# A delta-rule attention stage, reordered and unrolled: six chunks in flight, one q scale per token, and operations moved between VectorE, ScalarE and GpSimd

**Profile.** How to read it: one execution, slowest core, us unless ns; L and a number is a source line. 1 busy time by engine, 2 the same in 40 slices (tenths; PEclk the granted TensorE clock), 3 DMA queues, 4 the chain that set the end, 5 groups by cost and what they waited for, 6 DMA issues and landing times.

```text
span 1055.9 us, 27611 instructions
## 1 busy us (share of the span) xinstructions
PE 895.9 (85%) x10771; PEld 831.3 (79%) x10771; DVE 687.3 (65%) x1057; ACT 516.8 (49%) x889; POOL 520.5 (49%) x440
## 2 busy tenths in 40 slices
PE   2687878777777878767989989898999999999998
PEld 1576767666666767657979979798999999999998
DVE  6799999899989999879692672925533333333331
ACT  3587878678777878755341331414422322322320
POOL 4778787778778787437461341614322222222210
PEclk9899999999999999999999999999999999999999
DMA  8011111121211123013102020024110110110000
GB/s 291 3 39 48 47 54 43 35 62 33 62 35 61 34 62 107 17 69 115 58 15 76 0 89 0 15 97 146 57 46 16 30 45 15 30 45 15 30 23 23
DMA packets 36908, 55.13 MB, mean 52 GB/s; under 512 B 6464, under 2 KB 33344, under 8 KB 36800
## 3 DMA queue, kind: packets, MB, share of 16 engines
q1 hardware_dynamic: 36800, 53.59, 15.7%
HBM read 39.42 MB, written 14.16 MB: 51 GB/s over the span
## 4 chain that ended last, share of the span: by engine, by line
PE 38%; issue 22%; DVE 18%; POOL 17%; ACT 3%; DMA 0%; POOLq 0%; DVEq 0%; SPq 0%; ACTq 0%
PE bank L829 11%; PE bank L831 11%; PE bank L830 11%; POOL alo L1769 5%; DVE r L1256 3%; POOL nat L1760 3%; POOL beta_mask L1744 3%; POOL ksq L1739 2%; POOL ub_t L1776 1%; DVE turns L1252 1%; POOL nat L1763 1%; DVE r L1254 1%; DVE turns L1250 1%; DVE z L1264 1%; DVE wfull L1051 1%
## 5 line engine op out<-in xcount | busy, mean ns | idle before, releaser
L1694 ACT ACTIVATE h_hi<-bank 128x384 fp32r<-128x384 f32 x96 | 47.3, 492 | 147.9 <-PE bank L831 147.9
L1769 POOL TENSOR_TENSOR alo<-wfull,ahi 128x512 f16<-128x512 f32 x96 | 111.4, 1164 | 8.3 <-ACT ahi L1433 7.6
L1067 DVE TENSOR_TENSOR zt<-bank,const 128x512 f16<-128x512 f32 x144 | 98.9, 687 | 23.3 <-PE bank L647 21.1
L1382 DVE SCALAR_TENSOR_TENSOR h_lo<-bank,h_hi 128x384 fp32r<-128x384 f32 x96 | 53.3, 557 | 93.2 <-ACT h_hi L1694 93.2
L1433 ACT ACTIVATE trit<-bank 128x512 f16<-128x512 f32 x144 | 85.6, 594 | 32.5 <-PE bank L676 29.1
L829 PE MATMUL bank<-wtok,z 128*128 128x384 f32 x288 | 97.9, 340 | 2.7 <-DVE z L1264 2.6
L829 PE MATMUL bank<-xn_hi,w_hi 128*128 128x384 f32 x288 | 96.4, 335 | 3.6 <-issue 2.5
L830 PE MATMUL bank<-wtok,z 128*128 128x384 f32 x288 | 97.0, 337 | 0.0
L831 PE MATMUL bank<-wtok,z 128*128 128x384 f32 x288 | 96.9, 337 | 0.0
L831 PE MATMUL bank<-h_hi,w_lo 128*128 128x384 f32 x288 | 96.3, 334 | 0.0
L829 PE MATMUL bank<-h_hi,w_hi 128*128 128x384 f32 x288 | 96.3, 334 | 0.0
(11 more groups left out here) (173 smaller groups left out, 2868.7 us busy)
## 6 DMA issues: line engine op xcount, KB each, us to landing
kq<-k_tokens SPq DMA_DIRECT2D x24, 192.0 KB, 2.5
kq<-q_tokens SPq DMA_DIRECT2D x24, 192.0 KB, 2.5
vall<-v_tokens SPq DMA_DIRECT2D x4, 1152.0 KB, 11.8
vraw<-v_tokens SPq DMA_DIRECT2D x24, 192.0 KB, 3.4
x_attention<-y_t SPq DMA_DIRECT2D x24, 192.0 KB, 1.9
xn<-x_attention SPq DMA_DIRECT2D x4, 1152.0 KB, 5.9
x_second<-ut SPq DMA_DIRECT2D x24, 192.0 KB, 1.9
x<-x_second SPq DMA_DIRECT2D x8, 576.0 KB, 4.2
```

What stands on the lines that cost most here:

```text
L1067: v.tensor_tensor(first_half(zt[lv], lv), compact(bank_z, lv), mask, ALU.mult).then_inc(z_sb, 1)
L1382: v.scalar_tensor_tensor(h_lo[:, f, :], banks[2 + f % 3][:, 0:TB], 0.0, h_hi[:, f, :].bitcast(F32), ALU.max, ALU.subtract).then_inc(hlo_ok, 1)
L1694: a_.activation(h_hi[:, f, :], banks[2 + f % 3][:, 0:TB], ACT.Relu).then_inc(hhi_ok, 1)
L1769: g_.tensor_tensor(alo[o % RING][part], wfull[u % 2][:, :, :], ahi[o % RING][part], ALU.subtract)\
```

**Starting point.**

| quantity | value |
|---|---|
| median of three runs | 1057.99 us |
| the profiled execution, time and span | 1057.72 us, 1055.9 us |
| TensorE matmul busy | 895.9 us (85%) |
| TensorE weight load busy | 831.3 us (79%) |
| VectorE busy | 687.3 us (65%) |
| ScalarE busy | 516.8 us (49%) |
| GpSimd busy | 520.5 us (49%) |
| first and last start of an eviction into y_t (24 in all) | 67.0 us, 482.3 us |
| mean granted TensorE clock, share of full speed | 0.985 |

**Reference program.**

```python
k_n = k / (norm(k, axis=-1) + 1e-6)
state = zeros((B, H, D, D))
for t in range(S):
    y[:, :, t] = einsum('bhd,bhde->bhe', q[:, :, t], state)
    v_old = einsum('bhde,bhd->bhe', state, k_n[:, :, t])
    state = state + beta[:, :, t] * einsum('bhd,bhe->bhde', k_n[:, :, t], v[:, :, t] - v_old)

# second stage, x = y as (B, S, 384)
theta = x @ w_theta
yr = einsum('ts,bsd->btd', w_tok_r, x * cos(theta))
yi = einsum('ts,bsd->btd', w_tok_i, x * sin(theta))
u = x + yr + yi
x = u + relu(u @ w_ch)

# third stage
xn = layer_norm(x) * g_ln
out = x + relu(xn @ w_ch1) @ w_ch2
```

**Patch.** The rolled loop becomes one flat sequence of slots for all 24 chunks, with a new order on each engine. A slot g now holds the scaling's first half of chunk g + 5, its second half of g + 4, the prep of g + 3, the levels of g + 2, the solve of g + 1 and the outputs of g; the first slot is -5. The scale of q is one per token where it was one per token and head. The eviction of y moves from VectorE to ScalarE. The low half of the state moves from VectorE, and the scaling of v from ScalarE, to GpSimd. The transposed q is evicted by VectorE instead of ScalarE. The pair step (`tt1`) works on odd columns alone, after a copy of the even columns of the identity. The halves of k and q lie in one tile of five parts for each head, so that the second order of the halves of k shares the low half with the first. The beta of all chunks is loaded in one transfer. In the diff, lines of TensorE's old order, which stand above, are left out.

```diff
     STEPS = B * NCH
     RING = 3
     LEVELS = 6
+    K_PARTS = (0, 64)
+    Q_PARTS = 192
+    NAT = 320
     TB = HD
     NB = B * S // TB
...
@@ -120,9 +123,8 @@
         d16 = sba("d16", [P, HD], F16)
         u_t = sba("u_t", [P, HD], F32)
         ident4096 = sba("ident4096", [P, P], F16)
-        beta = [sba(f"beta{i}", [P, H], F32) for i in range(NCH)]
-        norms = [sba(f"norms{i}", [P, 2 * H], F32) for i in range(NCH)]
-        fy = sba("fy", [P, H], F32)
+        beta = sba("beta", [P, STEPS, H], F32)
+        fy = sba("fy", [P, 1], F32)
         vmax = sba("vmax", [P, 8], F32)
         end_a("z")
 
@@ -131,7 +133,7 @@
             if i != i_last:
                 inverse_buffers(i)
 
-        nat = [sba(f"nat{i}", [P, 3, H, P], F16) for i in range(NCH)]
+        nat = [sba(f"nat{i}", [P, H, NAT], F16) for i in range(NCH)]
         wfull = [sba(f"wfull{i}", [P, 4, P], F32) for i in range(2)]
         ksq = sba("ksq", [P, H, D], F32)
         vraw = [sba("vraw0", [P, HD], F32)]
...
+        def do(op, n, *args):
+            if 0 <= n < STEPS:
+                op(n // NCH, n % NCH, *args)
+
+        def solve(op, n, *args):
+
+            if n < LAST:
+                do(op, n, *args)
 
         def head(t, h):
             return t[:, h * D:(h + 1) * D]
 
+        FIRST, LAST = -5, STEPS - 1
         bank_tr = [banks[0], banks[1]]
         bank_z, bank_t, bank_tt = banks[2], banks[3], banks[4]
...
 
             def transposes(b, o, a):
 
+                wait(pe, nat_hi, b, NCH, o + 1)
+                wait(pe, nat_hi2, b, NCH, o + 1)
+                wait(pe, nat_lo, b, NCH, o + 1)
                 if a == 0:
-                    wait(pe, nat_hi, b, 2 * NCH, 2 * o + 2)
-                    wait(pe, nat_lo, b, 2 * NCH, 2 * o + 2)
                     wait(pe, w_ok, b, 4 * NCH, 4 * o)
                 else:
                     wait(pe, t1_sb, b, NCH, o)
                 tb = bank_tr[a][:, :].bitcast(F16)
+                c = K_PARTS[a]
                 for h in range(H):
-                    x = nc.tensor.transpose(tb[:, h * P:(h + 1) * P], nat[o % NCH][:, a, h, :], ident16[:, :])
-                x.then_inc(tr_mm, 1)
+                    x = nc.tensor.transpose(tb[:, h * P:(h + 1) * P], nat[o % NCH][:, h, c:c + P], ident16[:, :])
+                x.then_inc(tr_mm[a], 1)
 
             def transpose_q(b, o):
-                wait(pe, stk_sb, b, 3 * NCH, 3 * o + 1)
+                wait(pe, stk_sb[0], b, NCH, o + 1)
                 tb = bank_tr[0][:, :].bitcast(F16)
                 for h in range(H):
-                    x = nc.tensor.transpose(tb[:, h * P:(h + 1) * P], nat[o % NCH][:, 2, h, :], ident16[:, :])
-                x.then_inc(tr_mm, 1)
+                    x = nc.tensor.transpose(tb[:, h * P:(h + 1) * P], nat[o % NCH][:, h, Q_PARTS:Q_PARTS + P],
+                                            ident16[:, :])
+                x.then_inc(tr_mm[2], 1)
 
             def gram(b, o, u):
 
                 i = o % RING
                 if u == 0:
-                    wait(pe, stk_sb, b, 3 * NCH, 3 * o + 2)
+                    wait(pe, stk_sb[0], b, NCH, o + 1)
+                    wait(pe, stk_sb[1], b, NCH, o + 1)
                 elif u == 1:
-                    wait(pe, stk_sb, b, 3 * NCH, 3 * o + 3)
+                    wait(pe, stk_sb[2], b, NCH, o + 1)
                 else:
                     wait(pe, w_ok, b, 4 * NCH, 4 * o + u - 1)
...
@@ -654,7 +646,7 @@
                 i = o % RING
                 wait(pe, z_sb, b, 6 * NCH, 6 * o + lv + 1)
                 if lv == 0:
-                    wait(pe, tt1_ok, b, 2 * NCH, 2 * o + 2)
+                    wait(pe, tt1_ok, b, 3 * NCH, 3 * o + 3)
                 wait(pe, tt_sb, b, 6 * NCH, 6 * o + lv)
                 wait_t(b, o, lv)
                 dst, src = compact(bank_t, lv), first_half(zt[lv], lv)
@@ -667,8 +659,9 @@
 
             def level_tt(b, o, lv):
 
-                if lv == LEVELS - 1:
-                    wait(pe, z_sb, b, 6 * NCH, 6 * o + lv + 1)
+                wait(pe, z_sb, b, 6 * NCH, 6 * o + lv + 1)
+                if lv == 0:
+                    wait(pe, tt1_ok, b, 3 * NCH, 3 * o + 3)
                 wait(pe, tt_sb, b, 6 * NCH, 6 * o + lv)
                 dst, src = compact(bank_tt, lv), second_half(trit[o % RING], lv)
                 mm(dst, ident16[:, :], src, start=True, stop=False)
...
+            def emit(g):
+                solve(from_state, g + 1, 0, bank_r[0])
+                do(level_tt, g + 2, 0)
+                do(level_z, g + 2, 1)
+                do(transpose_q, g + 3)
+                solve(outputs, g)
+                do(level_t, g + 2, 1)
+                solve(first_solution, g + 1)
+                do(level_tt, g + 2, 1)
+                do(level_z, g + 2, 2)
+                solve(residual, g + 1)
+                do(gram, g + 3, 0)
+                do(level_t, g + 2, 2)
+                solve(correction, g + 1)
+                do(level_tt, g + 2, 2)
+                do(level_z, g + 2, 3)
+                do(gram, g + 3, 1)
+                do(gram, g + 3, 2)
+                do(level_t, g + 2, 3)
+                do(level_tt, g + 2, 3)
+                do(gram, g + 3, 3)
+                do(level_z, g + 2, 4)
+                solve(from_state, g + 1, 2, bank_y)
+                solve(new_state, g + 1)
+                do(level_t, g + 2, 4)
+                do(level_tt, g + 2, 4)
+                do(t1_transpose, g + 3)
+                do(level_z, g + 2, 5)
+                do(transposes, g + 4, 0)
+                do(level_z, g + 3, 0)
+                do(level_tt, g + 2, 5)
+                do(transposes, g + 4, 1)
+                do(level_t, g + 3, 0)
+
+            pe.wait_ge(consts16, 3)
+            for g in range(FIRST, LAST):
+                emit(g)
...
@@ -1023,23 +990,32 @@
             pe_scale = 2.0**-12
 
             def sums(b, o):
-                i = o % RING
+
                 wait(dve, ksq_ok, b, NCH, o + 1)
-                wait(dve, knq_ok, b, NCH, o)
+                wait(dve, sqrt_ok, b, NCH, o)
                 v.tensor_reduce(ksum[:, :], ksq[:, :, :], AX.X, ALU.add).then_inc(sums_ok, 1)
-                v.tensor_reduce(norms[o % NCH][:, H:2 * H], kq[i][:, 1, :].rearrange("p (h d) -> p h d", h=H), AX.X, ALU.max,
-                                apply_absolute_value=True).then_inc(sums_ok, 1)
+
+            def largest_q(b, o):
+                wait(dve, ksq_ok, b, NCH, o + 1)
+                v.tensor_reduce(norms[o % NCH][:, 2 * H:2 * H + 1], kq[o % RING][:, 1, :], AX.X, ALU.max,
+                                apply_absolute_value=True).then_inc(maxq_ok, 1)
 
             def norm(b, o):
 
                 i = o % NCH
                 wait(dve, sqrt_ok, b, NCH, o + 1)
-                wait(dve, sums_ok, b, 2 * NCH, 2 * o + 2)
+                wait(dve, knq_ok, b, NCH, o)
+                wait(dve, maxq_ok, b, NCH, o + 1)
                 v.tensor_scalar(norms[i][:, 0:H], norms[i][:, 0:H], 1e-6 / KS, None, ALU.add).then_inc(norm_ok, 1)
-                v.tensor_scalar(norms[i][:, H:2 * H], norms[i][:, H:2 * H], TINY, 1.0 / KS, ALU.max, ALU.mult)\
-                    .then_inc(norm_ok, 1)
+                v.tensor_scalar(norms[i][:, H:2 * H], norms[i][:, 2 * H:2 * H + 1].to_broadcast([P, H]), TINY, 1.0 / KS,
+                                ALU.max, ALU.mult).then_inc(norm_ok, 1)
                 wait(dve, norm_ok, b, 3 * NCH, 3 * o + 2)
-                v.reciprocal(rnorms[:, :], norms[i][:, :]).then_inc(norm_ok, 1)
+                v.reciprocal(rnorms[:, :], norms[i][:, 0:2 * H]).then_inc(norm_ok, 1)
+
+            def stack_q(b, o):
+                wait(dve, tr_mm[2], b, NCH, o + 1)
+                v.tensor_copy(stk[o % RING][:, 2, :, :].rearrange("p h t -> p (h t)"), bank_tr[0][:, :].bitcast(F16))\
+                    .then_inc(stk_sb[2], 1)
 
             def masked(b, o, u):
                 wait(dve, gram_mm, b, 4 * NCH, 4 * o + u + 1)
@@ -1053,12 +1029,15 @@
             def tt1(b, o):
 
                 i = o % RING
+                even, odd = (x[:, :, :].rearrange("p h (k two) -> p h k two", two=2)[:, :, :, e] for x, e in
+                             ((trit[i], 0), (trit[i], 1)))
+                a_odd = ahi[i][:, 0, :, :].rearrange("p h (k two) -> p h k two", two=2)[:, :, :, 1]
+                ident_even, ident_odd = (ident16[:, e::2] for e in range(2))
                 wait(dve, ahi_ok, b, 4 * NCH, 4 * o + 2)
-                v.tensor_tensor(trit[i][:, :, :], ahi[i][:, 0, :, :], over_heads(tt1_mask16[:, :], H), ALU.mult)\
-                    .then_inc(tt1_ok, 1)
-                wait(dve, tt1_ok, b, 2 * NCH, 2 * o + 1)
-                v.tensor_tensor(trit[i][:, :, :], trit[i][:, :, :], over_heads(ident16[:, :], H), ALU.add)\
-                    .then_inc(tt1_ok, 1)
+                v.tensor_copy(even, over_heads(ident_even, H)).then_inc(tt1_ok, 1)
```

(264 more changed lines are left out.)

178 lines of the change are left out of this document (4 added, 174 removed).

**Outcome.** Run time went up by 5.3%.

The changed kernel takes 1114.88 us (median of four runs, 1114.41 to 1115.07) against 1058.74 us before: a ratio of 1.0526, with a 95% interval of 1.0496 to 1.0557. It is 56 us slower.

What follows compares the result with a forecast made beforehand. VectorE was taken to bound the chunked recurrence; 1.65 us net plus 0.4 from the halts, about 2.05 a chunk, counted as 1.5 over 22 chunks (33 us), less 6 us for the added slot, gave 1031 us, range 1006 to 1054.

Steps and rivals of the forecast that it cites:

- The step that failed: Pair step on VectorE: from 1.23 + 1.29 us to three operations on 512 columns, at most 0.68 each; 0.47 us a chunk saved.
- What left VectorE: Per chunk VectorE loses the state's low half (1.02 us), the eviction of y (0.56) and 0.97 of the y factor.
- the evicted q: VectorE gains the eviction of the transposed q, 1024 columns, at most 2 x 0.68 = 1.37 us a chunk.
- the forecast 1.5: Gain per chunk in the recurrence: three quarters of about 2.05 us, counted as 1.5 us over 22 chunks, 33 us.
- The halts of TensorE's weight load: Two unexplained halts of about 4 us; if the loop's turn causes them, unrolling removes 8.2 us over 20 chunks, 0.4 a chunk.
- The longer lead-in: The longer pipeline adds one partly filled leading slot, put at 6 us.
- The rival named, GpSimd as the bound by its added work: GpSimd, holding the state's low half, bounds the recurrence: 18.6 us a chunk for 18.0, 1078 us; slower by over 1%: 0.08.

**Why the prediction was wrong.**

The forecast was 1031 us (range 1006 to 1054), faster; measured were 1114.88 us, slower by 5.3%. The main cause is the narrowed pair step, where it lies in the new order: its multiply and its add on VectorE read two tensors of SBUF, GpSimd reads SBUF beside them, the two exclude each other, and the step (a copy, a multiply and an add that prepare the pair blocks for TensorE) grew from a mean of 2.52 to 5.43 us a chunk. With the old step put back alone the changed kernel took 1052.5 us, 62 us less. With the narrow step kept and GpSimd's two long operations beside it cut to one column (left out otherwise) it took 1041.4 us.

- **The step that failed: "three operations on 512, at most 0.68 each by the eviction of that width: 0.47 saved".** The bound was taken from an eviction, which reads one of its tensors from PSUM. The pair step reads both from SBUF. Forecast -0.47 us a chunk, measured +2.91. The term stood in the forecast for a gain of about 8 us (three quarters of 0.47 over 22 chunks); with the old step put back the kernel gained 62. So the step makes 70 of the 84 us by which the forecast was off, and the other 14 lie in the rest of the sum. Behind the term stood another error: VectorE's busy time was taken for its work, while it holds waits. At their shortest the old multiply took 0.74 us and the old add 0.69 (in the last chunk of the run with the old step put back), so more than 1 us of the 2.52 was waiting already, and half the columns could not halve it. The rows before the change gave the warning: an operation on eight columns had a mean of 1.17 us (the factor of y) while another on eight columns (the norm) took 0.16, and a low half of 384 columns took 1.02 where the sum of the state, also 384, took 0.54.
- **It was neither form nor order alone.** The narrow step in the old order cost 12 us (1071.9 against 1059.5). The new order with the old step gained 7 (1052.5). Together they lost 56. The old order had shorter operations of GpSimd beside the step; the new one merges the low halves of k and q into one of 1.8 us and puts the beta mask of 1.9 us right behind it.
- **What the exclusion cost further on.** TensorE waited 70 us in 18 chunks for the step's add, 3.9 us each, against 23 us in 20 before. In the chunk at 292 us TensorE was busy 0.85 us of 5; in the 3 us after it the granted clock was 0.55 (the lower of its two levels, 1.2 GHz, for most of it), and the step's transposes had a mean of 291 ns where they had 220. The step's own growth over the old form in the new order, 5.43 - 3.19 = 2.24 us, makes 54 of the 62 us; that the clock makes the other 8 was only argued.
- **What left VectorE: right. What that was worth: too much.** The factor of y fell to 0.15 us (forecast 0.2), the low half of the state and the eviction of y left it, and the evicted q cost 0.68 us, half of the 1.37 allowed. The order put back less than hoped: with the old pair step the 23 chunk periods took 396.4 us for 409.6, 0.57 a chunk for the forecast 1.5. The rows account for it: 1.92 us a chunk left VectorE net, but the old step too takes longer in the new order (3.19 for 2.52 us) and the norm's add rose from 0.16 to 0.76, together 1.27, which leaves 0.65. Much of what left had been waiting: the shortest factor of y before took 0.22 us for a mean of 1.17, the shortest low half 0.54 for 1.02.
- **The halts of TensorE's weight load:** two of about 4 us before, none in the changed kernel. The rolled kernel with the narrow step has two as well, of 3.5 us at most, and none of the three other unrolled runs has any. Unrolling without the new order was not run, so the link is likely and not shown, and so is what the halts were worth.
- **The longer lead-in, put at 6 us: right but for the step.** The first right side of the solve starts 10.1 us later in the changed kernel and 6.3 us later with the old pair step.
- **The rival named, GpSimd as the bound by its added work: wrong in its mechanism.** GpSimd was busy 73 us of 100 and stood waiting for ScalarE's and VectorE's results, 84 us in 18 chunks. It slowed the kernel by when it worked. The 18.6 us a chunk of that rival were worked out from no row.

The page "SBUF — State Buffer" of the Trainium skill, section "Who interferes with whom", states that an operation of VectorE with two SBUF inputs contends with one of GpSimd that reads SBUF, and that the later one blocks until the other is done. The traces agree: the multiply at 292.54 us ended 0.58 us after GpSimd's operation, and the add 0.58 us after the next. The page "VectorE: DVE Perf Modes" of the Trainium skill, section "Mode 2×_1P — pack two bf16 into one 32-bit read", asks, for two 16-bit elements in one cycle, for a step of one between them. That agrees with the undisturbed adds here, 0.69 us for 1024 contiguous columns and 0.73 us for 512 at a step of two.

**What to carry to other kernels.**

Price an operation by a row with operands in the same memories: on VectorE a row that reads PSUM says nothing of one that reads its tensors from SBUF beside a busy GpSimd. Before an operation on VectorE is halved in width, look whether the same instruction is ever quicker when GpSimd is idle; if so, a part of its cost is its neighbours, and a third instruction can be a third wait. When two in-order engines exclude each other so, lay their timelines side by side for every reordering, and expect a wait taken from one operation to turn up at another.

**What the runs showed of the hardware.**

A blocked operation counts as busy and is in no list of waits: it shows only as a spread of durations for one form (the narrow multiply 0.72 to 2.16 us; the norm's add on eight columns 0.16 in the kernel before and 1.76 with the beta mask moved later). The blocking goes both ways: GpSimd's beta mask took 2.34 us for 1.89 and its low half 1.60 for 1.16 beside the narrow step. There it passed from hand to hand: multiply and add each waited for one GpSimd operation, and each held up the next one. That is not so of every operation. The norm's add, with the beta mask moved later, started while one GpSimd operation ran and stood through that and the next (1.76 us), in some chunks through two whole ones (2.00 us), while GpSimd's own operations kept their 0.82 and 1.15 us. Operations with one tensor in SBUF are held too: the norm's add, and the copy of the identity, 0.46 us at its shortest and 1.01 in most chunks. An every-other-column operation on 512 16-bit elements took as long (0.73 us) as a contiguous one on 1024 (0.69 us). VectorE's eviction of 1024 16-bit columns from PSUM, a copy, took 0.68 us, as long as one of 512 32-bit columns with a second tensor.
